# Two mixtures behind an attention on one core: waits reordered in both mixtures and the last unit, and one column's weight sums moved behind its first form

## The chip, the cores and the metric

One NeuronCore of a Trainium2 chip. The metric is the device time of one execution in microseconds, as the median of several runs.

## The reference

Attention with linear cost, a gated product, and a mixture of four experts, all in fp32:

```python
q_s = softmax(q, over head_dim);  k_s = softmax(k, over seq)      # each sum + 1e-09
x = q_s @ (k_s^T @ v), heads joined                                # 2304 x 512
h = ((x @ w1) * (x @ w2)) @ w3 @ w_out                             # "the first mixture"
p = domain_probs / sum(domain_probs)
out = sum over e of p[:, e] * (relu(h @ W1[e]) @ W2[e])            # the experts, 4 of 1024
```

## The kernel before

Every fp32 product is made of three matmuls on values split in a high and a low half (`three`: high x high, high x low, low x high), six matmuls of 128x384 for a *product* over two blocks of the contraction. The 2x2 block products of both mixtures are made by a scheme with seven products (Strassen and Winograd): from the weights seven *forms* (A11, A12, S4, A22, S1, S2, S3) and from the activations seven (B11, B21, T1 to T4, B22). Each form has a high half (`form_hi` on ACT, the first line of `weight_form` on POOL) and a low half (`form_lo`, DVE or POOL; the second line of `weight_form`). S1 to S4 are sums of quarters of the weights, which POOL makes in `weight_sums` (L360 to L365) from `stage`, into which SP loads one column of weights; T1 to T4 are differences, made by `t_form` (L864) on DVE or POOL.

**Stages.** (1) w3 and w_out are multiplied together, and the attention is computed (up to about 120 us). (2) The first mixture: 24 units, 8 columns m of the weights times 3 pairs pb of blocks of 384 tokens. (3) The experts: 16 groups of weights times 3 pairs, 48 units; two by two they run in a loop, the first and the last six are written out. (4) The output goes out as it becomes final.

**A unit of the first mixture.** PE (`mix_slot` of the tensor engine) issues A11(n), A22(n-1), S4(n-1), S2(n), A12(n), then eight output tiles of unit n-1 (`mix_out`, 3 matmuls each, on three PSUM banks in turn), S1(n), S3(n). A11, S2, S3 and A22 go one after the other onto the same bank; between them ACT takes snapshots of it (`snapshot`, L552), and DVE adds these to other banks: c22 (L895), a_first (L927, named c11 for PE), a_second (L935). `gate` (L912) multiplies, `gate_lo` (L918) makes the low half that `mix_out` reads. From the second column on the eight output tiles are added to `whole` by DVE (`mix_add`, L944); tile t + 3 of PE needs the bank of tile t, so it waits for that add. DVE's order in such a unit is c22, gate, a_second, gate, two gate_lo, a_first, eight adds.

**A unit of the experts.** PE (`slot`) issues A11, then A22 and S4 of the unit before (`behind`), S2, six output tiles of 512 columns (`project`), A12, S1, S3. ACT and DVE make c11, c12, c22 and c21, the relu's high half (`relu_hi`, L603, ACT) and low half (`relu_lo`, L962, DVE) into `hT`, which is single: its first token half is read by tiles 0 to 2 and its second by tiles 3 to 5. `add_out` (L1000, L1002) scales and adds the tiles.

**What sets the order.** Each engine runs its own list in order; semaphores are waited for with `wait_ge`. The lists are written out by hand. So an instruction that waits holds up all behind it on its engine. At the entry to the experts each list also has the forms of the new activations between its steps (`t_form(4, T4)` stands for pair 4 mod 3, second round).

POOL made the sums of column 1 as soon as the attention left it free, and the forms of that column when PE had used those of column 0:

```python
            for m in range(1, KF - 2):
                weight_sums(m)
                for form in MADE:
                    weight_form(m, form)
                mix_rows(m)
```

Of the kernel before, what the change touches and what calls it, by code (L numbers as in the profile page):

```python
# [13 lines left out]
def attention_then_two_mixtures(nc, q, k, v, moe_w12, moe_w3t, moe_w_out, probs, exp_w1, exp_w2, out):  # L14
# [7 lines left out]
    KF = F // P  # L22
# [95 lines left out]
    with ExitStack() as ctx:  # L118
# [213 lines left out]
        def _(pool):  # L332
# [37 lines left out]
            def weight_form(m, form):  # L370

                of = sums[:, SUM_OF[form]] if form in SUM_OF else WHOLE_OF[form]
                to = uf_of(m)
                if m == KF - 1:
                    pool.wait_ge(w_split, KF - 2)
                elif m:
                    pool.wait_ge(prod[form], users_of(m - 2 if m == KF else m - 1))
                nc.gpsimd.tensor_scalar(to[:, form, HI], of, 1.0, 0.0, ALU.mult, ALU.add).then_inc(pool_hi, 1)  # L378
                pool.wait_ge(pool_hi, m * 7 + MADE.index(form) + 1)
                nc.gpsimd.tensor_tensor(to[:, form, LO], of, to[:, form, HI].bitcast(F32), ALU.subtract).then_inc(form_ready[form], 1)  # L380
# [58 lines left out]
            query_norm(5)  # L439
            for m in range(1, KF - 2):  # L440
                weight_sums(m)
# [41 lines left out]
        def _(act):  # L483
# [124 lines left out]

            def slot_begin(e, par, ahead=True):

                n = e + NM
                act.wait_ge(prod[S3], n)
                snapshot(2, X_BANK[1 - par])
                if ahead:
                    act.wait_ge(prod[A11], n + 1)
                    snapshot(0, X_BANK[par])
                act.wait_ge(c22_ready, n)
# [4 lines left out]
                relu_hi(C12, 0, 1, Z_BANK)  # L622
                if ahead:
                    act.wait_ge(prod[S2], n + 1)
                    snapshot(1, X_BANK[par])

# [142 lines left out]
            relu_c11(0)  # L769
            form_hi(4, T4)  # L770
            slot_begin(1, 1)
            form_hi(5, B11)
            form_hi(5, B21)
            form_hi(5, T1)
            form_hi(5, T2)
# [8 lines left out]
            with act.Fori(1, NG // 2 - 1) as gp:  # L784
                for s in range(1, 2 * NPB + 1):
                    slot(gp * (2 * NPB) + s, s % 2)
            for s in range(1, 2 * NPB):
                slot(NE - 2 * NPB + s, s % 2)
            slot_begin(NE, 0, ahead=False)

        @block.vector
        def _(dve):
# [152 lines left out]

            def mix_slot(n, ahead=True):

                mix_c22(n - 1)
                gate(n - 1, 0)
                a_second(n - 1)  # L950
                gate(n - 1, 1)
                gate_lo(n - 1, 0)
                gate_lo(n - 1, 1)
                if ahead:
                    a_first(n)
                if n > NPB:
                    mix_add(n - 1)

# [156 lines left out]
            t_form(4, T1)  # L1115
            t_form(4, T2)
            t_form(4, T4)
            mix_slot(NM, ahead=False)
            nc.vector.memset(token[:, 0:1], 0.0).then_inc(acc_added, O0)
# [5 lines left out]
            t_form(5, T1)  # L1125
            add_out(1, 0, 0, True, 0, 2)
            form_lo(4, T3)
            add_out(1, 0, 0, True, 2, 3)
            t_form(5, T2)
            add_out(1, 0, 0, True, 3, 4)  # L1130
            t_form(5, T4)
            add_out(1, 0, 0, True, 4, 6)
            form_lo(5, T2)
            begin_c(1)
            form_lo(4, T4)
            finish_c(2, 0)
            t_form(5, T3)
# [11 lines left out]
            with dve.Fori(1, NG // 2 - 1) as gp:  # L1149
                for s in range(1, 2 * NPB + 1):  # L1150
# [3 lines left out]
                    begin_c(e)  # L1154
            for s in range(1, 2 * NPB + 1):
                e = NE - 2 * NPB + s
                finish_c(e, s % 2)
                add_out(e, (s - 1) % NPB, NG // 2 - 1, False)
                if s < 2 * NPB:
                    begin_c(e)  # L1160

        @block.tensor
        def _(pe):
# [182 lines left out]

            def project(e):

                for t in range(PAIR_TILES):
                    th, col = t // TT, (t % TT) * P  # L1350
# [20 lines left out]

            def slot(e, gi, pb, par, ahead=True):

                n, now = e + NM, X_BANK[par]
                pb_past, g_past = (pb - 1) % NPB, gi - 1 if pb == 0 else gi
                if ahead:
                    operands(gi, pb, A11, B11)
                    product(uf, A11, B11, pb, now, True)
                behind(n, g_past, pb_past, X_BANK[1 - par])
                if ahead:  # L1380
                    operands(gi, pb, S2, T2)
                    pe.wait_ge(snapped[0], n + 1)
                    product(uf, S2, T2, pb, now, False)
                if pb_past == 0:
                    pe.wait_ge(u2_ready, g_past + 1)
                project(e)
                if ahead:
                    operands(gi, pb, A12, B21)
                    product(uf, A12, B21, pb, Y_BANK, True)
                    operands(gi, pb, S1, T1)  # L1390
                    product(uf, S1, T1, pb, Z_BANK, True)
                    operands(gi, pb, S3, T3)
                    pe.wait_ge(snapped[1], n + 1)
                    product(uf, S3, T3, pb, now, False)

# [109 lines left out]
            with pe.Fori(0, NG // 2 - 1) as gp:  # L1505
                for s in range(1, 2 * NPB + 1):
                    slot(gp * (2 * NPB) + s, gp * 2 + s // NPB, s % NPB, s % 2)
            for s in range(1, 2 * NPB):
                slot(NE - 2 * NPB + s, NG - 2 + s // NPB, s % NPB, s % 2)
            slot(NE, NG, 0, 0, ahead=False)  # L1510


# [45 lines left out]
```

## Time and profile before

| | |
|---|---|
| three runs | 1133.59, 1135.00, 1135.19 us, median 1135.0 |
| the profiled execution | 1133.92 us |
| its span, first to last instruction | 1131.8 us |
| granted clock of TensorE | 1.00 |
| busy: PE, PE weight loads | 1116.3, 1018.1 us |
| busy: DVE, POOL, ACT | 696.3, 393.7, 318.5 us |

The 2.1 us between the span and the execution's time lie around the program. Times in the trace count from the start of the span. A row of the timeline has start, duration, engine, line, operation, output and input, and in brackets how long the engine was idle before it and who ended that. Records of matmuls are longer than the 0.17 us at which they follow each other, and their ends are modelled: their starts tell PE's pace.

### The profile page before, as it was taken

How to read it: one execution, taken by the hardware profiler on the slowest of the kernel's cores; microseconds unless marked ns; L12 is line 12 of the kernel's file. 1: busy time of each engine (PE TensorE's matmuls, PEld its weight loads, DVE VectorE, ACT ScalarE, POOL GpSimd, SP SyncE). 2: the span in 40 equal slices, each digit the busy share in tenths (PEclk: the TensorE clock that was granted, in tenths of full speed). 3: DMA queues.
4: the chain of work that ended last, by engine and by line, in shares of the span. 5: the costliest groups of instructions: out<-in, count | busy, mean ns of one | idle time of the engine just before them, and what ended most of it. 6: DMA issues, size and time to landing. Idle time of an engine off the chain costs nothing.

```text
span 1131.8 us, 16686 instructions
## 1 busy us (share of the span) xinstructions
PE 1116.3 (99%) x6160; PEld 1018.1 (90%) x6160; DVE 696.3 (62%) x1085; ACT 318.5 (28%) x641; POOL 393.7 (35%) x509
## 2 busy tenths in 40 slices
PE   8999999999999999999999999999999999999998
PEld 7877999999999989889999899998899998899997
DVE  6779667676678875555555555555555555555555
ACT  5788621212214331122221122211122211222211
POOL 1582332344353843324223132341323422224210
PEclk9999999999999999999999999999999999999999
DMA  7840000000000101001000010010100101001012
GB/s 291 315 159 1 20 10 10 19 20 19 19 20 1 56 1 38 20 19 37 19 19 21 16 37 19 19 37 0 37 19 19 37 0 37 19 19 37 1 56 112
DMA packets 12604, 46.76 MB, mean 41 GB/s; under 512 B 1552, under 2 KB 1552, under 8 KB 11536
## 3 DMA queue, kind: packets, MB, share of 16 engines
q1 hardware_dynamic: 12560, 46.18, 11.6%
q8 instruction: 27, 0.44, 0.2%
q14 instruction: 17, 0.14, 0.0%
HBM read 41.46 MB, written 4.72 MB: 41 GB/s over the span
## 4 chain that ended last, share of the span: by engine, by line
PE 93%; DVE 3%; issue 1%; POOL 1%; ACT 1%; DMA 1%; SPq 0%; DVEq 0%; ACTq 0%
PE bank L1166 31%; PE bank L1167 30%; PE bank L1168 30%; PE bank L1210 1%; DVE whole L944 1%; PE bank L1236 1%; POOL qb L342 1%; DMA wout_raw<-in_moe_w_out 1%; PE bank L1223 1%; DVE qsum L831 0%; PE bank L1195 0%; DVE xf L874 0%; DVE xf_raw L864 0%; DVE acc L1000 0%; POOL qb L349 0%
## 5 line engine op out<-in xcount | busy, mean ns | idle before, releaser
L1166 PE MATMUL bank<-xf,uf 128*128 128x384 f32 x966 | 324.4, 336 | 5.8 <-issue 2.2
L1168 PE MATMUL bank<-xf,uf 128*128 128x384 f32 x966 | 323.4, 335 | 0.0
L1167 PE MATMUL bank<-xf,uf 128*128 128x384 f32 x966 | 323.1, 334 | 0.0
L1002 DVE SCALAR_TENSOR_TENSOR acc<-bank,pg,acc 128x512 f32<-128x512 f32 x270 | 202.7, 751 | 169.5 <-PE bank L1168 169.4
L603 ACT ACTIVATE hT<-bank 128x384 fp32r<-128x384 f32 x192 | 94.2, 490 | 508.1 <-DVE bank L974 439.0
L1168 PE MATMUL bank<-u,hT 128*128 128x512 f32 x576 | 225.0, 391 | 0.0
L1167 PE MATMUL bank<-u,hT 128*128 128x512 f32 x576 | 224.9, 391 | 0.0
L1166 PE MATMUL bank<-u,hT 128*128 128x512 f32 x576 | 224.2, 389 | 0.2 <-issue 0.2
L1166 PEld LDWEIGHTS bank<-xf,uf 128*128 128x128 f32 x966 | 181.3, 188 | 11.1 <-issue 5.9
L1167 PEld LDWEIGHTS bank<-xf,uf 128*128 128x128 f32 x966 | 181.4, 188 | 1.8
L1168 PEld LDWEIGHTS bank<-xf,uf 128*128 128x128 f32 x966 | 181.3, 188 | 0.0
L552 ACT ACTIVATE snap<-bank 128x384 f32<-128x384 f32 x216 | 105.9, 491 | 227.4 <-PE bank L1168 227.4
L962 DVE SCALAR_TENSOR_TENSOR hT<-bank,hT 128x384 fp32r<-128x384 f32 x192 | 107.1, 558 | 99.0 <-ACT hT L603 94.4
L378 POOL TENSOR_SCALAR uf<-stage 128x256 fp32r<-128x256 f32 x69 | 29.5, 428 | 386.0 <-PE bank L1168 385.9
L1168 PEld LDWEIGHTS bank<-u,hT 128*128 128x128 f32 x576 | 108.1, 188 | 22.6
L1166 PEld LDWEIGHTS bank<-u,hT 128*128 128x128 f32 x576 | 108.2, 188 | 22.3 <-issue 0.5
L1167 PEld LDWEIGHTS bank<-u,hT 128*128 128x128 f32 x576 | 108.1, 188 | 21.6
L895 DVE TENSOR_TENSOR bank<-bank,snap 128x384 f32<-128x384 f32 x72 | 40.8, 566 | 79.3 <-ACT snap L552 76.8
L944 DVE TENSOR_TENSOR whole<-bank,whole 128x384 f32<-128x384 f32 x168 | 85.7, 554 | 0.2 <-PE bank L1168 0.2
L380 POOL TENSOR_TENSOR uf<-sums,uf 128x256 fp32r<-128x256 f32 x92 | 68.0, 740 | 7.7
L378 POOL TENSOR_SCALAR uf<-sums 128x256 fp32r<-128x256 f32 x92 | 38.3, 416 | 58.2 <-PE bank L1168 58.2
L1166 PE MATMUL bank<-g,wf 128*128 128x384 f32 x168 | 58.1, 346 | 0.0
(106 smaller groups left out, 1186.3 us busy)
## 6 DMA issues: line engine op xcount, KB each, us to landing
stage<-in_exp_w SPq DMA_DIRECT2D x16, 512.0 KB, 3.3
u_raw<-in_exp_w SPq DMA_DIRECT2D x15, 512.0 KB, 3.3
kT<-in_k SPq DMA_DIRECT2D x4, 1152.0 KB, 8.3
qb<-in_q SPq DMA_DIRECT2D x6, 768.0 KB, 6.9
out<-acc SPq DMA_DIRECT2D x18, 256.0 KB, 2.0
vb<-in_v SPq DMA_DIRECT2D x4, 1024.0 KB, 5.7
stage<-in_moe_w SPq DMA_DIRECT2D x8, 512.0 KB, 3.3
stage<-in_moe_w3t SPq DMA_DIRECT2D x4, 512.0 KB, 3.4
```

Source lines behind the costliest of these rows:

```text
L342: nc.gpsimd.tensor_tensor(raw, raw, qmax[i % 2][:].unsqueeze(2).broadcast_to((P, TT * H, D)), ALU.subtract).then_inc(q_shifted, 1)
L378: nc.gpsimd.tensor_scalar(to[:, form, HI], of, 1.0, 0.0, ALU.mult, ALU.add).then_inc(pool_hi, 1)
L380: nc.gpsimd.tensor_tensor(to[:, form, LO], of, to[:, form, HI].bitcast(F32), ALU.subtract).then_inc(form_ready[form], 1)
L552: nc.scalar.activation(snap[:, i, :], ps[:, 0:TB], ACT.Copy).then_inc(snapped[i], 1)
L603: nc.scalar.activation(hT[:, HI, j, th, :], ps[:, 0:TB], ACT.Relu).then_inc(hi_done[blk], 1)
L895: nc.vector.tensor_tensor(W_BANK[:, 0:TB], Z_BANK[:, 0:TB], snap[:, 2, :], ALU.add).then_inc(c22_ready, 1)
L944: nc.vector.tensor_tensor(to, O_BANK[(MIX_TILES * n + t) % TT][:, 0:TB], to, ALU.add).then_inc(mix_added, 1)
L962: nc.vector.scalar_tensor_tensor(hT[:, LO, j, th, :], ps[:, 0:TB], 0.0, hT[:, HI, j, th, :].bitcast(F32), ALU.max, ALU.subtract).then_inc( ...
L1002: nc.vector.scalar_tensor_tensor(acc[:, tile, :], O_BANK[t % TT], scale, acc[:, tile, :], ALU.mult, ALU.add).then_inc(acc_added, 1)
L1166: nc.tensor.matmul(ps, w_hi_, x_hi_, start=start, stop=False, skip_group_check=onto)
L1167: nc.tensor.matmul(ps, w_hi_, x_lo_, start=False, stop=False, skip_group_check=onto)
L1168: return nc.tensor.matmul(ps, w_lo_, x_hi_, start=False, stop=stop, skip_group_check=onto)
```

## The change

1. POOL: the first form (A11) of column 1 is made first and the column's four sums behind it. For that `weight_form` waits for the column's load itself, in every column.
2. DVE, first mixture: the eight adds stand ahead of a_first, in every unit that has adds.
3. Entry to the experts: on DVE c22 of the last unit goes ahead of `t_form(4, T4)`, one more output tile ahead of `form_lo(4, T3)`, and `form_lo(4, T4)` ahead of `form_lo(5, T2)`; on ACT `form_hi(4, T4)` goes behind the steps of slot 1 and two other forms.
4. The last two slots are one piece of their own on PE, ACT and DVE. PE issues three output tiles of unit 47, S3, A12, S1 and A22 of unit 48, the other three tiles, S4, and the last six tiles; there is no empty slot with only A22 and S4 ahead of the last tiles.

```diff
             def weight_form(m, form):
 
+                pool.wait_ge(u1_in, (m + 1) * 16)
...
-            for m in range(1, KF - 2):
+            weight_form(1, A11)
+            weight_sums(1)
+            for form in MADE[1:]:
+                weight_form(1, form)
+            mix_rows(1)
+            for m in range(2, KF - 2):
...
             relu_c11(0)
-            form_hi(4, T4)
             slot_begin(1, 1)
             form_hi(5, B11)
             form_hi(5, B21)
+            form_hi(4, T4)
...
-            for s in range(1, 2 * NPB):
+            for s in range(1, 2 * NPB - 1):
                 slot(NE - 2 * NPB + s, s % 2)
-            slot_begin(NE, 0, ahead=False)
+            slot_begin(NE - 1, 1)
+            act.wait_ge(prod[S3], NM + NE)
+            snapshot(2, X_BANK[1])
+            relu_c11(NE - 1)
+            act.wait_ge(prod[A22], NM + NE)
+            relu_hi(C21, 1, 0, X_BANK[1])
+            act.wait_ge(c22_ready, NM + NE)
+            act.wait_ge(out_ready, (NE - 1) * PAIR_TILES)
+            relu_hi(C22, 1, 1, W_BANK)
+            act.wait_ge(c12_ready, NM + NE)
+            relu_hi(C12, 0, 1, Z_BANK)
...
-            def mix_slot(n, ahead=True):
-
-                mix_c22(n - 1)
+            def mix_slot(n, ahead=True, added=False):
+
+                if not added:
+                    mix_c22(n - 1)
                 gate(n - 1, 0)
                 a_second(n - 1)
                 gate(n - 1, 1)
                 gate_lo(n - 1, 0)
                 gate_lo(n - 1, 1)
+                if n > NPB:
+                    mix_add(n - 1)
                 if ahead:
                     a_first(n)
-                if n > NPB:
-                    mix_add(n - 1)
...
             t_form(4, T2)
+            mix_c22(NM - 1)
             t_form(4, T4)
-            mix_slot(NM, ahead=False)
+            mix_slot(NM, ahead=False, added=True)
...
-            add_out(1, 0, 0, True, 0, 2)
+            add_out(1, 0, 0, True, 0, 3)
             form_lo(4, T3)
-            add_out(1, 0, 0, True, 2, 3)
+            add_out(1, 0, 0, True, 3, 4)
             t_form(5, T2)
-            add_out(1, 0, 0, True, 3, 4)
+            add_out(1, 0, 0, True, 4, 5)
             t_form(5, T4)
-            add_out(1, 0, 0, True, 4, 6)
-            form_lo(5, T2)
+            add_out(1, 0, 0, True, 5, 6)
             begin_c(1)
             form_lo(4, T4)
+            form_lo(5, T2)
             finish_c(2, 0)
...
+            finish_c(NE - 1, 1)
+            add_out(NE - 1, NPB - 2, NG // 2 - 1, False, 0, TT)
+            begin_c(NE - 1)
+            c22_part(NM + NE)
+            relu_lo(C21, 1, 0, X_BANK[1], NE)
+            add_out(NE - 1, NPB - 2, NG // 2 - 1, False, TT)
+            relu_lo(C22, 1, 1, W_BANK, NE)
+            dve.wait_ge(snapped[1], NM + NE)
+            c12_part(NM + NE)
+            relu_lo(C12, 0, 1, Z_BANK, NE)
+            add_out(NE, NPB - 1, NG // 2 - 1, False)
...
+            def last_slots():
+
+                n, e, gi, pb, now = NM + NE - 1, NE - 1, NG - 1, NPB - 1, X_BANK[1]
+                operands(gi, pb, A11, B11)
+                product(uf, A11, B11, pb, now, True)
+                behind(n, gi, pb - 1, X_BANK[0])
+                operands(gi, pb, S2, T2)
+                pe.wait_ge(snapped[0], n + 1)
+                product(uf, S2, T2, pb, now, False)
+                project(e, 0, TT)
+                operands(gi, pb, S3, T3)
+                pe.wait_ge(snapped[1], n + 1)
+                product(uf, S3, T3, pb, now, False)
+                operands(gi, pb, A12, B21)
+                product(uf, A12, B21, pb, Y_BANK, True)
+                pe.wait_ge(lo_done[C12], e)
+                operands(gi, pb, S1, T1)
+                product(uf, S1, T1, pb, Z_BANK, True)
+                operands(gi, pb, A22, T4)
+                pe.wait_ge(snapped[2], n + 1)
+                product(uf, A22, T4, pb, now, False)
+                project(e, TT)
+                operands(gi, pb, S4, B22)
+                pe.wait_ge(c22_ready, n + 1)
+                product(uf, S4, B22, pb, Z_BANK, False)
+                project(NE)
```

How the lists move, at three places. On POOL, behind the last `query_norm` of the attention (`qb_85`), where `uf<-stage` is a form of a plain quarter and `uf<-sums` one of a sum. Before:

```order
L349 TENSOR_TENSOR qb_85<-qb_85,qrec_102 128x1536
L360 TENSOR_TENSOR sums<-stage 128x256
L361 TENSOR_TENSOR sums<-stage 128x256
L363 TENSOR_TENSOR sums<-sums,stage 128x256
L365 TENSOR_TENSOR sums<-stage,sums 128x256
L378 TENSOR_SCALAR uf<-stage 128x256
L380 TENSOR_TENSOR uf<-stage,uf 128x256
```

Now:

```order
L349 TENSOR_TENSOR qb_85<-qb_85,qrec_102 128x1536
L379 TENSOR_SCALAR uf<-stage 128x256
L381 TENSOR_TENSOR uf<-stage,uf 128x256
L360 TENSOR_TENSOR sums<-stage 128x256
L361 TENSOR_TENSOR sums<-stage 128x256
L363 TENSOR_TENSOR sums<-sums,stage 128x256
L365 TENSOR_TENSOR sums<-stage,sums 128x256
```

The two instructions of form A11 now stand ahead of the four sums, and with them the wait for the last product that reads the form of column 0.

On DVE, in a unit of the first mixture (`whole_56` is the pair's accumulator, `a_sb` what a_first and a_second write). Before:

```order
L912 TENSOR_TENSOR bank<-bank,a_sb 128x384
L918 TENSOR_TENSOR g<-bank,g 128x384 x2
L927 TENSOR_TENSOR a_sb<-bank,snap 128x384
L944 TENSOR_TENSOR whole_56<-bank,whole_56 128x384 x8
L895 TENSOR_TENSOR bank<-bank,snap 128x384
```

Now:

```order
L926 TENSOR_TENSOR bank<-bank,a_sb 128x384
L932 TENSOR_TENSOR g<-bank,g 128x384 x2
L958 TENSOR_TENSOR whole_56<-bank,whole_56 128x384 x8
L941 TENSOR_TENSOR a_sb<-bank,snap 128x384
L909 TENSOR_TENSOR bank<-bank,snap 128x384
```

The eight adds stand directly behind the second gate_lo, and a_first between them and the next unit's c22.

On DVE at the entry to the experts, from the second tile of expert unit 1 on (`xf1_50` are low halves of pair 4, `xf2_51` of pair 5, `acc_58` the scaled output tiles, `bank2<-bank2` c11). Before:

```order
L1000 TENSOR_SCALAR acc_58<-bank6,pg_109 128x512
L874 TENSOR_TENSOR xf1_50<-xf_raw1_53,xf1_50 128x768
L1000 TENSOR_SCALAR acc_58<-bank7,pg_109 128x512
L864 TENSOR_TENSOR xf_raw2_54<-whole2_57,xf_raw2_54 128x768
L1000 TENSOR_SCALAR acc_58<-bank5,pg_109 128x512
L864 TENSOR_TENSOR xf_raw2_54<-whole2_57,xf_raw2_54 128x768
L1000 TENSOR_SCALAR acc_58<-bank6,pg_109 128x512
L1000 TENSOR_SCALAR acc_58<-bank7,pg_109 128x512
L874 TENSOR_TENSOR xf2_51<-xf_raw2_54,xf2_51 128x768
L974 TENSOR_TENSOR bank2<-bank2,snap_63 128x384
L962 SCALAR_TENSOR_TENSOR hT_68<-bank2,hT_68 128x384
L874 TENSOR_TENSOR xf1_50<-xf_raw1_53,xf1_50 128x768
```

Now:

```order
L1015 TENSOR_SCALAR acc_58<-bank7,pg_109 128x512
L888 TENSOR_TENSOR xf1_50<-xf_raw1_53,xf1_50 128x768
L1015 TENSOR_SCALAR acc_58<-bank5,pg_109 128x512
L878 TENSOR_TENSOR xf_raw2_54<-whole2_57,xf_raw2_54 128x768
L1015 TENSOR_SCALAR acc_58<-bank6,pg_109 128x512
L878 TENSOR_TENSOR xf_raw2_54<-whole2_57,xf_raw2_54 128x768
L1015 TENSOR_SCALAR acc_58<-bank7,pg_109 128x512
L989 TENSOR_TENSOR bank2<-bank2,snap_63 128x384
L977 SCALAR_TENSOR_TENSOR hT_68<-bank2,hT_68 128x384
L888 TENSOR_TENSOR xf1_50<-xf_raw1_53,xf1_50 128x768
L888 TENSOR_TENSOR xf2_51<-xf_raw2_54,xf2_51 128x768
L909 TENSOR_TENSOR bank4<-bank3,snap_63 128x384
```

The first low half (`form_lo(4, T3)`) is one output tile later, and the one of pair 4 behind c11 (`form_lo(4, T4)`) has lost its predecessor of pair 5 (`form_lo(5, T2)`), which now stands between it and c22.

## Rows read from the trace of the kernel before

**Rows 1.** The page of the kernel before: busy time, share, instructions.
```profile
PE 1116.3 (99%) x6160; PEld 1018.1 (90%) x6160; DVE 696.3 (62%) x1085; ACT 318.5 (28%) x641; POOL 393.7 (35%) x509
```

**Rows 2.** Timeline of PE, 84.5 to 94.2 us: start, duration, instruction, [idle before].
```profile
94.14 0.41 PE L1166 MATMUL bank<-xf,uf 128*128 128x384 f32 x1 [2.22 <-issue]
```

**Rows 3.** Timeline of DVE, 87 to 104 us.
```profile
87.61 1.34 DVE L864 TENSOR_TENSOR xf_raw<-whole 128x768 f32<-128x768 f32 x1
...
93.09 0.94 DVE L874 TENSOR_TENSOR xf<-whole,xf 128x768 fp32r<-128x768 f32 x1
...
99.97 0.94 DVE L864 TENSOR_TENSOR xf_raw<-whole 128x768 f32<-128x768 f32 x1
...
103.66 0.56 DVE L895 TENSOR_TENSOR bank<-bank,snap 128x384 f32<-128x384 f32 x1
```

**Rows 4.** Timeline of POOL, 60 to 175 us.
```profile
87.42 0.72 POOL L360 TENSOR_TENSOR sums<-stage 128x256 f32<-128x256 f32 x1
...
91.03 1.32 POOL L365 TENSOR_TENSOR sums<-stage,sums 128x256 f32<-128x256 f32 x1
121.55 0.99 POOL L378 TENSOR_SCALAR uf<-stage 128x256 fp32r<-128x256 f32 x1 [29.19 <-PE bank L1168]
122.62 1.32 POOL L380 TENSOR_TENSOR uf<-stage,uf 128x256 fp32r<-128x256 f32 x1
127.72 0.41 POOL L378 TENSOR_SCALAR uf<-sums 128x256 fp32r<-128x256 f32 x1 [3.78 <-PE bank L1168]
...
143.52 0.74 POOL L365 TENSOR_TENSOR sums<-stage,sums 128x256 f32<-128x256 f32 x1
```

**Rows 5.** Timeline of DVE: adds of a steady and of the last unit; slot 23.
```profile
147.19 4.08 DVE L944 TENSOR_TENSOR whole<-bank,whole 128x384 f32<-128x384 f32 x8
...
362.73 0.56 DVE L895 TENSOR_TENSOR bank<-bank,snap 128x384 f32<-128x384 f32 x1
...
379.76 4.16 DVE L944 TENSOR_TENSOR whole<-bank,whole 128x384 f32<-128x384 f32 x8 [0.17 <-PE bank L1168]
```

**Rows 6.** Timeline of PE: the fourth output tile of the steady unit; slot 23.
```profile
147.57 0.34 PE L1168 MATMUL bank<-g,wf 128*128 128x384 f32 x1
147.79 0.44 PE L1166 MATMUL bank<-g,wf 128*128 128x384 f32 x1
148.07 0.34 PE L1167 MATMUL bank<-g,wf 128*128 128x384 f32 x1
...
363.62 0.33 PE L1166 MATMUL bank<-xf,uf 128*128 128x384 f32 x1
```

**Rows 7.** Waits, 146 to 311 us: who for whom, total, times, longest.
```profile
DVE bank L895 <- ACT snap L552: 28.4, 14, 2.1
...
PEld bank L1166 <- DVE whole L944: 3.0, 15, 0.2
```

**Rows 8.** Timeline of PE, 125 to 131 us.
```profile
128.51 0.33 PE L1166 MATMUL bank<-xf,uf 128*128 128x384 f32 x1
```

**Rows 9.** Timeline of PE at the entry to the experts.
```profile
375.74 0.45 PE L1166 MATMUL bank<-xf,uf_last 128*128 128x384 f32 x1 [0.33 <-DVE bank L895]
...
386.96 0.44 PE L1166 MATMUL bank<-xf,uf 128*128 128x384 f32 x1 [0.52 <-ACT snap L552]
...
404.23 0.45 PE L1166 MATMUL bank<-xf,uf 128*128 128x384 f32 x1 [1.20 <-DVE xf L874]
```

**Rows 10.** Timeline of DVE at the entry to the experts.
```profile
387.17 0.56 DVE L895 TENSOR_TENSOR bank<-bank,snap 128x384 f32<-128x384 f32 x1
...
393.85 2.63 DVE L874 TENSOR_TENSOR xf<-xf_raw,xf 128x768 fp32r<-128x768 f32 x1
...
400.77 0.94 DVE L874 TENSOR_TENSOR xf<-xf_raw,xf 128x768 fp32r<-128x768 f32 x1
...
403.23 0.95 DVE L874 TENSOR_TENSOR xf<-xf_raw,xf 128x768 fp32r<-128x768 f32 x1
```

**Rows 11.** Timeline of PE in the last unit.
```profile
1117.62 0.41 PE L1166 MATMUL bank<-xf,uf 128*128 128x384 f32 x1 [0.67 <-ACT snap L552]
...
1120.12 0.47 PE L1166 MATMUL bank<-u,hT 128*128 128x512 f32 x1 [0.18 <-issue]
```

More of the change, by code:

```diff
@@ L607, in relu_c11, with slot_begin @@
                 relu_hi(C11, 0, 0, Y_BANK)
-            def slot_begin(e, par, ahead=True):
+            def slot_begin(e, par):
                 n = e + NM
@@ L613, in slot_begin @@
                 snapshot(2, X_BANK[1 - par])
-                if ahead:
-                    act.wait_ge(prod[A11], n + 1)
-                    snapshot(0, X_BANK[par])
+                act.wait_ge(prod[A11], n + 1)
+                snapshot(0, X_BANK[par])
                 act.wait_ge(c22_ready, n)
@@ L622, in slot_begin @@
                 relu_hi(C12, 0, 1, Z_BANK)
-                if ahead:
-                    act.wait_ge(prod[S2], n + 1)
-                    snapshot(1, X_BANK[par])
+                act.wait_ge(prod[S2], n + 1)
+                snapshot(1, X_BANK[par])
             def slot(e, par):
@@ L1154, in _ @@
                     begin_c(e)
-            for s in range(1, 2 * NPB + 1):
+            for s in range(1, 2 * NPB - 1):
                 e = NE - 2 * NPB + s
@@ L1158, in _ @@
                 add_out(e, (s - 1) % NPB, NG // 2 - 1, False)
[L1159 to L1160 removed]
+                begin_c(e)
+            finish_c(NE - 1, 1)
[9 more added lines that the diff above has]
+            add_out(NE, NPB - 1, NG // 2 - 1, False)
         @block.tensor
@@ L1345, in operands, with project @@
                 pe.wait_ge(f_ready[pb][of], 2)
-            def project(e):
-                for t in range(PAIR_TILES):
+            def project(e, t0=0, t1=PAIR_TILES):
+                for t in range(t0, t1):
                     th, col = t // TT, (t % TT) * P
@@ L1370, in behind, with slot @@
                 product(uf, S4, B22, pb, Z_BANK, False)
-            def slot(e, gi, pb, par, ahead=True):
+            def slot(e, gi, pb, par):
                 n, now = e + NM, X_BANK[par]
                 pb_past, g_past = (pb - 1) % NPB, gi - 1 if pb == 0 else gi
-                if ahead:
-                    operands(gi, pb, A11, B11)
-                    product(uf, A11, B11, pb, now, True)
+                operands(gi, pb, A11, B11)
+                product(uf, A11, B11, pb, now, True)
                 behind(n, g_past, pb_past, X_BANK[1 - par])
[L1380 to L1383, printed above, removed]
+                operands(gi, pb, S2, T2)
+                pe.wait_ge(snapped[0], n + 1)
+                product(uf, S2, T2, pb, now, False)
                 if pb_past == 0:
@@ L1386, in slot @@
                 project(e)
[L1387 to L1394, printed above, removed]
+                operands(gi, pb, A12, B21)
[7 more added lines that the diff above has]
+                n, e, gi, pb, now = NM + NE - 1, NE - 1, NG - 1, NPB - 1, X_BANK[1]
+                operands(gi, pb, A11, B11)
+                product(uf, A11, B11, pb, now, True)
+                behind(n, gi, pb - 1, X_BANK[0])
+                operands(gi, pb, S2, T2)
+                pe.wait_ge(snapped[0], n + 1)
+                product(uf, S2, T2, pb, now, False)
+                project(e, 0, TT)
+                operands(gi, pb, S3, T3)
+                pe.wait_ge(snapped[1], n + 1)
+                product(uf, S3, T3, pb, now, False)
+                operands(gi, pb, A12, B21)
+                product(uf, A12, B21, pb, Y_BANK, True)
+                pe.wait_ge(lo_done[C12], e)
+                operands(gi, pb, S1, T1)
+                product(uf, S1, T1, pb, Z_BANK, True)
+                operands(gi, pb, A22, T4)
[6 more added lines that the diff above has]
+                project(NE)
             pe.wait_ge(warm_zeroed, 1)
@@ L1507, in _ @@
                     slot(gp * (2 * NPB) + s, gp * 2 + s // NPB, s % NPB, s % 2)
-            for s in range(1, 2 * NPB):
+            for s in range(1, 2 * NPB - 1):
                 slot(NE - 2 * NPB + s, NG - 2 + s // NPB, s % NPB, s % 2)
-            slot(NE, NG, 0, 0, ahead=False)
+            last_slots()
 _INS = ["q", "k", "v", "moe_w12", "moe_w3t", "moe_w_out", "probs", "exp_w1", "exp_w2"]
```

## The prediction

> **What bounds the kernel.** I read the page first: TensorE (PE) is busy for 1116.3 of the 1131.8 us [rows 1], at a granted clock of 1.00 (2.4 GHz). Idle time of the other engines is worth nothing by itself, and no matmul is removed. All that can be won are the 15.5 us in which PE waits, and time in which it runs on but slower than one 128x384 matmul per 0.17 us. So the second step was PE's own waits, looked up in the timeline one by one, with the question which other engine ended each. The change touches four places.
>
> The first is the 2.22 us ahead of the first matmul of the first mixture (94.14) [rows 2]. It is put down to "issue", but PE needs the low half of form B11 there, the DVE operation that starts at 93.09 and takes 0.94 [rows 3]: it ends 0.11 before PE starts. DVE works without a break from 87.61 on, and its four sums (L864) take until 93.09, 5.48 us. The same four for the next pair, from 99.97 to 103.66, take 3.69. The difference is POOL: it makes the second column's sums from 87.42 to 92.35, 0.72 us for the first and 1.32 for the last, where a later one takes 0.74 [rows 4].
>
> The second hides in no idle row. In each steady unit of the mixture the fourth output tile needs the bank from which DVE adds the first tile. DVE makes a_first ahead of the adds, so that these start at 147.19 [rows 5], and PE's matmuls around it start 0.22 and 0.28 apart instead of 0.17, a loss of 0.15 [rows 6]. PE's weight loads waited for that add 15 times in the 165 us from 146 on, 3.0 us in all [rows 7]; a part of it lies under the matmul before.
>
> The third is the entry to the experts, three waits: 0.33 (for c22), 0.52 (for a snapshot) and 1.20 (for the low half of T4) [rows 9]. The fourth is the last unit: 0.67 and 0.18 idle [rows 11]. A start after idle time costs more than its idle time: consecutive matmul records overlap by 0.16 (0.33 long, 0.17 apart), and the first one is 0.08 to 0.11 longer.
>
> **Part 1, POOL's sums.** Taken away at 87.42, they leave DVE its 3.69 instead of 5.48: the low half of B11 comes 1.79 earlier and PE starts at 92.35, behind the end of the keys' matmuls at 91.92 (94.14 - 2.22). From there to 120 DVE and PE wait for each other, so the start carries through. Price of an unforeseen second wait: nothing at best, all 1.79 at worst. In the new place the chain on POOL is form A11 (121.55 to 123.94 [rows 4]), then four sums. Alone they take 3.1, beside DVE 4.9 as at 87.42, so they end at 127.0 to 128.9. The next form, S2, started at 127.72 [rows 4], so it is up to 1.2 late; PE needs it about 4 us later than that (four products of 1.04 after 128.51 [rows 8]), and the later forms and the DMA for column 2 have more room. What they do cost is DVE: low halves T1 to T4 of the third pair now stand beside them. At (5.48 - 3.69) / 4 = 0.45 more each, T3 ends near 128.3 instead of 126.9; its product started at 128.51 [rows 8]. T2 is just about due. I take 0.1 (0 to 0.6). **Part 1: -1.7.**
> Which engine pays is not told by the row at 87.42, where both did. The Trainium skill ("SBUF — State Buffer", "Who interferes with whom") says that a DVE instruction with two SBUF inputs and a GpSimd one that reads SBUF exclude each other for a whole instruction. By that rule T3 could come three sums late, 0.6 past its product, and this part would give 1.2 instead of 1.7; the measured 1.79 for four pairs speaks for less than full exclusion on DVE's side.
> The added waits of weight_form cost nothing: for column 0 they ride on instructions that had none, elsewhere POOL waits for PE anyway (29.19 and 3.78 [rows 4]).
>
> **Part 2, adds ahead of a_first.** The adds of slots 4 to 23, 20 units, start right behind the gate. The last unit of the mixture already is of this form (no a_first there): its first add waited for PE, not the reverse (0.17 before 379.76 [rows 5]), and no stretched step stands in PE's records of that unit. So 20 x 0.15 = 3.0 (from 0, should PE's step have another cause, to 3.2). a_first itself comes 4.5 us later, but its result is used only by the next unit, and DVE then idles ahead of c22: 28.4 us in 14 units, 2.0 each [rows 7]. One exception: in slot 23 DVE goes from three low halves straight to c22 at 362.73, ending 0.33 ahead of the product that needs it (363.62, S4) [rows 5, 6]. The adds follow PE, so a_first now pushes this by 0.45: 0.2 us of new wait, 0.3 with the slow start. **Part 2: -2.7.**
>
> **Part 3, entry to the experts.** (a) c22 goes in front of t_form(4, T4), so PE's wait at 375.74 goes: 0.33 + 0.16 overlap + 0.1 slow start = 0.6. DVE's a_first, now late, leaves the last adds tight: 0.1 back. -0.5. (b) ACT takes the snapshot ahead of form T4; PE's wait at 386.96 (0.52, with overlap and slow start 0.8) goes. But the next product needs c22, which starts on DVE at 387.17 [rows 10] behind form_lo(4, T1), and nothing there moves: it ends at 387.73, and PE would want it at 387.3. What is late next takes two thirds: -0.25. (c) form_lo(4, T4) at 403.23 [rows 10] stood behind form_lo(5, T2) and a form_lo(4, T3) that POOL's low halves beside it stretched to 2.63 us. Now T2 (at 400.77, 0.9) is behind it and T3 is taken once POOL is nearly through: T4 ends about 1.3 earlier, so of PE's 1.20 + 0.16 hardly 0.1 is left. Behind it c22 has one more low half in front and comes only 0.4 earlier, which costs PE 0.3 of that again. -0.95 (from -0.4, if POOL stretches another operation instead, to -1.6). **Part 3: -1.7.**
>
> **Part 4, last unit.** The last products stand between the halves of project(47), so the snapshots and the chain c11, c22, c21 run under three output tiles (4.1 us each half). I walked it with the durations of the last unit: the snapshot behind S3 is done 1.4 us before PE comes to A22, c22 over 3 us before S4, C21's low half 3.8 us before the last project. ACT's relu of C22 now waits for out_ready of all six tiles, and C12's relu comes behind it: C12's low half is done 2.2 us after the last S4, and the fourth of the last six tiles asks for it 4.1 us after. So both waits go: 0.67 + 0.16, 0.18 + 0.16, and twice 0.08 [rows 11] = 1.3 (from 0.9). The tail (last add, its DMA) is the same. **Part 4: -1.3.**
>
> **Sum**: 1.7 + 2.7 + 1.7 + 1.3 = 7.4 us. Against the profiled execution (1133.92 for a span of 1131.8) that gives 1126.5; the median of the three runs is 1135.0, 1.1 above it, so I forecast 1127.5. A measurement of this kernel tells about 0.2% (2.3 us) from no change.
>
> **Rivals.**
> 1. The steps of 0.22 and 0.28 in the units are not the adds' doing (a switch of weights, say). For it: no idle time is booked. Against: they sit at the one tile that reuses the first added bank, and the unit without a_first lacks them. Then 3.0 is missing: 1130.6. Chance 0.09.
> 2. The waits move rather than vanish: this and part 1 both fall through, because PE finds the next late operand at once (as in 3b). Then about 3 us remain, of which a run can show less than 2.3: 1132.5 to 1134. For it: DVE is 62% busy and in order. Against: its idle time behind the adds. Chance 0.05.
> 3. Slower: a_first behind the adds pushes c22 in every unit, as in slot 23. Price: its 0.46 to 0.55 per unit, 20 x 0.46 = 9.2 against 4.7 from the other parts: 1139.5. It decides where DVE's idle time before c22 is under 0.46 and c22 has no slack; the trace has this in one unit of 20. Chance 0.03.
> The forecast's case keeps 0.83.
>
> **Range and chances.** The best of every part (1.8, 2.9, 3.0, 1.4) is 9.1, the worst of the forecast's case (1.2, 2.3, 0.8, 0.9) is 5.2: from 1125.9 to 1129.8 on the median, and one more below if the runs lie like the profiled one. With rival 1 the range is 1124.8 to 1131.0. Faster by over 0.2%: 0.83 + 0.09 = 0.92. Within 0.2%: 0.05. Slower: 0.03.
>
> **What would show it.** PE idle about 10 us instead of 15.5; its first product of the mixture 0.4 behind the keys' matmuls; four L864 sums in 3.7 us; no 0.22 and 0.28 steps in the units, which repeat every 11.45 instead of 11.60 us; at the entry one wait of about 0.4 for c22 and a small one for T4; no wait in the last unit. The forecast is wrong if the unit still takes 11.60, or if PE waits for c22 in more than one unit of the mixture.

## The result, and the profile after

| | before | after |
|---|---|---|
| median (range) of 10 runs each | 1134.97 us (1133.56 to 1136.46) | 1131.15 us (1130.07 to 1132.13) |
| ratio, 95% interval | | 0.9966 [0.9958, 0.9974] |
| profiled execution, its span | 1133.92, 1131.8 us | 1130.66, 1128.1 us |

The change gains 3.8 us where 7.4 were forecast: the direction was right, and the time lies 0.15 us outside the range (1124.8 to 1131.0).

The page of the kernel after, busy times and the group of PE with most idle time ahead of it (busy, mean ns; idle before):

```profile
PE 1113.7 (99%) x6160; PEld 1020.3 (90%) x6160; DVE 699.7 (62%) x1085; ACT 318.3 (28%) x641; POOL 394.9 (35%) x509
...
L1192 PE MATMUL bank<-xf,uf 128*128 128x384 f32 x966 | 324.5, 336 | 3.9 <-DVE bank L909 2.1
```

PE is idle for 14.4 us; it was 15.5 [rows 1], and 10 were forecast. PE's waits over the whole span say what is new (c22 is L909 now; who for whom, total, times, longest):

```profile
PE bank L1192 <- DVE bank L909: 3.4, 2, 2.1
...
PE bank L1192 <- ACT snap L558: 0.7, 1, 0.7
...
PE bank L1192 <- DVE xf L888: 0.5, 1, 0.5
PE bank L1192 <- issue: 0.4, 1, 0.4
```

Both kernels issue the same 6160 matmuls, so I set the start of each against the start of the same one before; the difference is the **lead** of the kernel after (how much earlier it is there). Timeline of PE after, the places at which the lead changes (start, duration, [idle before]):

```profile
92.24 0.41 PE L1192 MATMUL bank<-xf,uf 128*128 128x384 f32 x1 [0.44 <-issue]
...
146.94 0.34 PE L1192 MATMUL bank<-g,wf 128*128 128x384 f32 x1
147.12 0.34 PE L1193 MATMUL bank<-g,wf 128*128 128x384 f32 x1
...
359.71 0.44 PE L1192 MATMUL bank<-xf,uf 128*128 128x384 f32 x1
...
372.81 0.44 PE L1192 MATMUL bank<-xf,uf_last 128*128 128x384 f32 x1 [1.33 <-DVE bank L909]
...
376.22 0.44 PE L1192 MATMUL bank<-g,wf_last 128*128 128x384 f32 x1
...
387.00 0.41 PE L1192 MATMUL bank<-xf,uf 128*128 128x384 f32 x1 [2.07 <-DVE bank L909]
...
402.91 0.41 PE L1192 MATMUL bank<-xf,uf 128*128 128x384 f32 x1
```

| stretch | lead at its end | change | forecast |
|---|---|---|---|
| start to first matmul of the mixture (94.14 against 92.24) | 1.89 | +1.8, and 0.1 of noise at the start | 1.7 |
| units up to slot 22 | 4.15 | +2.3: 0.12 to 0.18 in each of 17 units, none in two; 0.1 lost between | 3.0 (20 units, one of them in slot 23) |
| slot 23 | 3.92 | -0.2: 0.36 lost at c22, 0.12 gained by its own unit | -0.3 |
| entry: c22 (372.81), first output tile (376.22) | 2.65 | **-1.3** | +0.5 |
| entry: snapshot | 3.36 | +0.7 | +0.8 |
| entry: c22 (387.00) | 1.06 | **-2.3** | -0.55 |
| entry: T4, then c22 (402.91) | 2.39 | +1.6, then -0.3 | +0.95 |
| last unit | 3.67 | +1.25 | 1.3 |

Nearly all of the lead that is lost goes in two waits for c22 within 15 us. Timeline of DVE there after (L878 is `t_form`, L888 `form_lo`), where the three forms of L878 are T1, T2 and T4 of pair 4 and L888 is T1's low half:

```profile
368.30 1.46 DVE L878 TENSOR_TENSOR xf_raw<-whole 128x768 f32<-128x768 f32 x1
369.89 2.39 DVE L878 TENSOR_TENSOR xf_raw<-whole,xf_raw 128x768 f32<-128x768 f32 x1
372.20 0.55 DVE L909 TENSOR_TENSOR bank<-bank,snap 128x384 f32<-128x384 f32 x1
372.67 1.50 DVE L878 TENSOR_TENSOR xf_raw<-whole,xf_raw 128x768 f32<-128x768 f32 x1
...
383.69 2.69 DVE L888 TENSOR_TENSOR xf<-xf_raw,xf 128x768 fp32r<-128x768 f32 x1
386.30 0.55 DVE L909 TENSOR_TENSOR bank<-bank,snap 128x384 f32<-128x384 f32 x1
```

And POOL in the same time:

```profile
368.21 0.74 POOL L381 TENSOR_TENSOR uf<-stage,uf 128x256 fp32r<-128x256 f32 x1
368.90 2.56 POOL L399 TENSOR_TENSOR xf<-whole,xf 128x768 fp32r<-128x768 f32 x1
...
372.63 0.73 POOL L381 TENSOR_TENSOR uf<-sums,uf 128x256 fp32r<-128x256 f32 x1
...
383.17 2.39 POOL L416 TENSOR_TENSOR u<-u_first,u 128x1024 fp32r<-128x1024 f32 x1
```

Such a form takes DVE 0.95 us alone. Each of the four started on DVE while an instruction of POOL was running, and each ended 0.8 us after that instruction's end: POOL's ends are 368.95, 371.46, 373.36 and 385.56, the forms' 369.76, 372.28, 374.17 and 386.38. It is so in every trace of this case: 155 forms of this size (128x768) started on DVE while an instruction of POOL had 0.15 us or more to go, 11 of them before and 12 after, and all ended 0.80 to 0.82 us behind it. The instructions with an input in PSUM (c22, the gates, the adds) take 0.54 to 0.57 in all traces, whatever POOL does. Before, T1's forms met POOL in the other order. DVE before, t_form(4, T1) and form_lo(4, T1), and POOL's low half of the experts' first output weights:

```profile
371.75 0.95 DVE L864 TENSOR_TENSOR xf_raw<-whole 128x768 f32<-128x768 f32 x1
...
386.31 0.95 DVE L874 TENSOR_TENSOR xf<-xf_raw,xf 128x768 fp32r<-128x768 f32 x1
```

```profile
386.36 3.17 POOL L415 TENSOR_TENSOR u<-u_first,u 128x1024 fp32r<-128x1024 f32 x1
```

There DVE came 0.05 us ahead, and it was POOL that paid (3.17 against 2.39). **Theory A**: whoever starts second waits for the first one's end; the change moved DVE and POOL by different amounts, so that DVE became the second one, ahead of c22. **Theory B**: the new places of the steps alone make c22 late, whatever POOL does.

### The profile page after: what moved, and what is told of

Read it like the earlier page. It is cut to its first block, busy times and chain, and to the rows that moved or that the text cites. A ratio compares the mean times of both kernels' runs of the same rounds, so it can differ in the third digit from the quotient of the medians.

```text
span 1128.1 us, 16828 instructions
## 1 busy us (share of the span) xinstructions
PE 1113.7 (99%) x6160; PEld 1020.3 (90%) x6160; DVE 699.7 (62%) x1085; ACT 318.3 (28%) x641; POOL 394.9 (35%) x509
## 4 chain that ended last, share of the span: by engine, by line
PE 93%; DVE 3%; POOL 1%; issue 1%; ACT 1%; DMA 1%; SPq 0%; DVEq 0%; ACTq 0%
PE bank L1192 31%; PE bank L1194 30%; PE bank L1193 30%; PE bank L1236 1%; DVE whole L958 1%; PE bank L1262 1%; POOL qb L342 1%; DMA wout_raw<-in_moe_w_out 1%; PE bank L1249 1%; DVE qsum L845 0%; PE bank L1221 0%; DVE xf L888 0%; DVE xf_raw L878 0%; POOL qb L349 0%; DVE kneg L823 0%
## 5 line engine op out<-in xcount | busy, mean ns | idle before, releaser
L909 DVE TENSOR_TENSOR bank<-bank,snap 128x384 f32<-128x384 f32 x72 | 40.7, 565 | 69.6 <-ACT snap L558 68.3
```

The costliest lines, as they stand in the source:

```text
L909: nc.vector.tensor_tensor(W_BANK[:, 0:TB], Z_BANK[:, 0:TB], snap[:, 2, :], ALU.add).then_inc(c22_ready, 1)
```

## Experiments

Times of one group were taken on one chip, beside the kernel before on it. "Lead" is against the profiled kernel before.

**The parts alone** (kernel before: 1134.66).

Part 3 alone, with its new order of output tiles and low halves at the entry:

```diff
+            mix_c22(NM - 1)
             t_form(4, T4)
-            mix_slot(NM, ahead=False)
+            mix_slot(NM, ahead=False, added=True)
...
-            form_hi(4, T4)
             slot_begin(1, 1)
             form_hi(5, B11)
             form_hi(5, B21)
+            form_hi(4, T4)
```

> The kernel before with the edits at the entry to the experts alone (parts 1, 2 and 4 undone). Theory A (port): the edits themselves are sound; what cost 1.0 and 2.2 us in the changed kernel is that DVE's forms started there behind a POOL instruction that was already running, and that timing comes from the late a_first of slot 23. Then here t_form(4, T1) and T2 take 0.95 each, form_lo(4, T1) under 1.3, PE waits under 0.6 for c22 in slot 1, and the kernel is 1.0 to 1.8 us faster than before (0.9985 to 0.991). Rival B (the edits bring the wait): ACT's earlier snapshot lets POOL and PE run ahead; form_lo(4, T1) takes 2.4 or more here too and PE waits 2 us for c22: 0 to 1.5 us slower than before.

Measured: 1134.3, ratio 0.9993 [0.9981, 1.0004]: no clear change, and less than the 1.0 us expected at least. In the profile c22 ends earlier and its wait is gone (+0.5), but `t_form(4, T4)` starts 0.06 us behind POOL's form, and the first output tile waits for the gate behind it (-0.8). DVE, then POOL:

```profile
375.87 2.59 DVE L864 TENSOR_TENSOR xf_raw<-whole,xf_raw 128x768 f32<-128x768 f32 x1
```

```profile
375.81 1.83 POOL L398 TENSOR_TENSOR xf<-whole,xf 128x768 fp32r<-128x768 f32 x1
```

The snapshot gives +0.7 and T4 +1.4, the c22 behind them takes back 0.5 and 0.4. The entry's edits bring 0.9 of the 1.7 forecast even where nothing else moves.

Parts 1, 2 and 4, part 3 undone (the diff above, reversed, and the order of adds and low halves of before):

> The changed kernel with the old order at the entry to the experts (part 3 undone). Theory A: a_first is still late, so T1, T2 and now T4 stand ahead of c22, each stretched by POOL; PE waits about 2.5 to 3 us for c22 of the last unit of the mixture, and the whole is 2 to 3.5 us faster than before, no better than the changed kernel's 3.8. Rival B: the losses go with the edits, 1.8 + 2.0 + 1.2 = 5.0 us faster than before.

Measured: 1132.94, 0.9978 [0.9967, 0.9989], a gain of 1.7 where 2 to 3.5 were expected. The entry costs without part 3 too: c22 comes behind three forms, T1 1.51 and T2 2.38 us long, and PE waits 2.46 us for it. The loss is not part 3's making; part 3 makes it smaller.

Part 2 alone:

```diff
-                if ahead:
-                    a_first(n)
                 if n > NPB:
                     mix_add(n - 1)
+                if ahead:
+                    a_first(n)
```

> The kernel before with the eight adds ahead of a_first alone. Both theories: the units of the mixture give 20 x 0.13 less 0.35 in slot 23, PE is 2.2 us ahead at the end of unit 22. Theory A: from there t_form(4, T1), T2 and T4 stand beside POOL's forms, start 0.45 later against it, and c22 comes 2 us later than PE wants it: 0 to 1 us faster than before in all. Rival B: the entry goes as before, 2.2 us faster.

Measured: 1136.48, 1.0015 [1.0004, 1.0026], **slower** than before. A miss: 0 to 1 us less was expected. The units bring their 2.4 us and slot 23 takes 0.3; then T1 and T2 at the entry take 1.44 and 2.38 us, and PE waits 2.39 us for c22:

```profile
375.18 0.55 PE L1167 MATMUL bank<-xf,uf_last 128*128 128x384 f32 x1 [2.39 <-DVE bank L895]
```

That takes 2.1 us of the lead of 2.6. PE's matmuls behind it follow each other at 0.32 us for a while and take 1.5 more (the last section), the snapshot and c22 of the next unit 0.8. So the kernel is slower by the wait and by the slow matmuls behind it, not by the wait alone. What a part is worth depends on where its lead lets DVE and POOL meet.

Part 1 alone:

```diff
+            weight_form(1, A11)
+            weight_sums(1)
+            for form in MADE[1:]:
+                weight_form(1, form)
+            mix_rows(1)
-            for m in range(1, KF - 2):
+            for m in range(2, KF - 2):
```

> The kernel before with POOL's sums of column 1 behind form A11 alone. Both theories: four t_forms in 3.7 us, PE starts the mixture 1.8 us earlier and nothing is given back beside the sums' new place: 1.6 to 1.9 us faster (0.9985). Rival: the sums' new place costs T2 and T3 0.3 or more, 1.2 us.

Measured: 1131.97, 0.9971 [0.9962, 0.9981]. Lead 1.8 (net of noise at the start) at the first product, and no less at 146 us, past the sums' new place. It falls by 0.3 in the steady units behind that, but so it does with part 3 alone and with part 4 alone, whose steady units are those of before: there too most units take 11.61 to 11.63 us, and in the profiled kernel before 11.60. Across the mixture a lead is good to 0.3 only. The median gains 2.7, more than the trace; the last section says why.

**Who comes first** (kernel before: 1134.33). The changed kernel, each with one move. The changed kernel itself was not run again in this group; its profiled span of 1128.1 us is a better measure beside these four than its median of 1131.15, which holds executions with a lower granted clock of TensorE (last section; without them 1130.7).

```diff
                 pool.wait_ge(pool_u2, gi + 1)
+                if first:
+                    pool.wait_ge(f_ready[1][T1], 2)
                 nc.gpsimd.tensor_tensor(u2[:, LO]
```

> The changed kernel, with POOL's low half of the first output weights started only behind DVE's form_lo(4, T1). Theory A (a DVE operation with both inputs in SBUF that starts while a POOL one runs is held until that one is over; the order 'DVE first' costs DVE nothing): form_lo(4, T1) takes 0.95 us instead of 2.69, c22 of the next unit ends 1.7 us earlier, the wait of 2.1 us that PE has there falls to 0.4 to 0.6, and POOL's operation takes more than 1.9 us; the time is 1.0 to 1.8 us under the changed kernel's 1131.15, so 1129.4 to 1130.1. Theory B (the wait comes from the place of the form ahead of c22, whatever POOL does; the 2.69 us are ACT's or a transfer's doing): form_lo(4, T1) stays at 2.5 us or more, the wait at 2 us, and the time within 0.4 us of 1131.15.

Measured: 1129.09, 0.9956 [0.9941, 0.9971]. DVE's instructions and their places are those of the changed kernel; only POOL waits. Timelines of DVE and POOL:

```profile
383.17 0.95 DVE L890 TENSOR_TENSOR xf<-xf_raw,xf 128x768 fp32r<-128x768 f32 x1
384.04 0.56 DVE L911 TENSOR_TENSOR bank<-bank,snap 128x384 f32<-128x384 f32 x1
```

```profile
384.27 2.39 POOL L418 TENSOR_TENSOR u<-u_first,u 128x1024 fp32r<-128x1024 f32 x1 [1.69 <-DVE xf L890]
```

The low half takes 0.95 instead of 2.69, and PE waits 0.33 us for c22 instead of 2.07. Theory B needed 2.5 us or more: it falls. (The time is 0.3 below the range expected.)

```diff
             begin_c(0)
-            form_lo(4, T1)
             dve.wait_ge(pchain, 4)
             finish_c(1, 1)
+            form_lo(4, T1)
             t_form(5, T1)
```

> The changed kernel, with DVE's form_lo(4, T1) moved from ahead of the first finish_c to behind it. Both theories: c22 no longer stands behind a stretched form, and PE's wait of 2.1 us at 384.6 us goes to 0.5 or less. Theory A as well: form_lo(4, T1) at its new place takes 0.95 us if POOL's form starts behind it and over 2 us if it starts inside one, and that costs nothing, because PE needs T1 12 us later. The waits for T4 behind it return in part, since PE arrives 2 us earlier (0.2 to 0.8 us). Time 1129.2 to 1130.0. If the wait of 2.1 us were only moved (c22 late for another reason), 1131.1.

Measured: 1128.92, 0.9951 [0.9936, 0.9966]: the wait at 385 us is gone. The time is 0.3 below the range expected. The next meeting shows at once, `t_form(5, T1)` on DVE 0.19 us behind a form of POOL:

```profile
388.34 2.60 DVE L878 TENSOR_TENSOR xf_raw<-whole 128x768 f32<-128x768 f32 x1
```

```profile
388.15 1.96 POOL L399 TENSOR_TENSOR xf<-whole,xf 128x768 fp32r<-128x768 f32 x1 [0.96 <-ACT xf L555]
```

The adds behind it are late, and PE waits 0.7 us for one.

```diff
             t_form(4, T1)
-            t_form(4, T2)
             mix_c22(NM - 1)
+            t_form(4, T2)
             t_form(4, T4)
```

> The changed kernel, with c22 of the last mixture unit one place earlier still, between t_form(4, T1) and t_form(4, T2). c22's inputs are there from about 370.0 us (the snapshot behind S3, which ends at 369.1). Theory A (t_form(4, T2) is held by POOL's form, which ran 368.90 to 371.46): c22 ends near 370.6, the wait of 1.3 us at 371.2 goes, t_form(4, T2) ends with POOL's form plus 0.95, at 372.4 to 373.0, and the gates, 0.3 to 0.8 us earlier than now, let through the first output tile: its wait grows to 0.7 to 1.2 us. Net 0.4 to 0.8 us under 1131.15. If instead the place of c22 is not what PE waits for (its snapshot or S1 late), the wait of 1.3 us stays to over a half and the time within 0.3 us of 1131.15.

Measured: 1129.65, 0.9963 [0.9949, 0.9976]. c22 no longer stands behind T2, the wait of 1.33 is gone, the first output tile waits 0.8 for the gate, as expected. PE then reaches the unchanged low half of T1 (2.76 us here) and waits 2.15 us for the c22 behind it. DVE:

```profile
369.73 0.57 DVE L909 TENSOR_TENSOR bank<-bank,snap 128x384 f32<-128x384 f32 x1 [0.25 <-ACT snap L558]
...
382.60 2.76 DVE L888 TENSOR_TENSOR xf<-xf_raw,xf 128x768 fp32r<-128x768 f32 x1
```

Both moves:

> Both moves of the last two kernels together. Theory A: the gains add up but for what the entry's later waits take back: 1128.4 to 1129.6 us. If they share one wait (the one only puts the other off), no better than the better of the two.

Measured: 1128.39, 0.9946 [0.9932, 0.9961]. In the profiles they add up: the span is 2.4 us under the changed kernel's, with one move alone 1.4 and 0.9. The 0.7 us wait for an add stays (`t_form(5, T1)` again 2.60).

**How far this goes** (kernel before: 1135.32; another chip than the last group's, so differences of some tenths between the two groups say little).

```diff
             finish_c(1, 1)
-            form_lo(4, T1)
             t_form(5, T1)
             add_out(1, 0, 0, True, 0, 3)
+            form_lo(4, T1)
             form_lo(4, T3)
```

> Both moves of the last kernel, but form_lo(4, T1) three output adds further back still, so that t_form(5, T1) follows finish_c directly. In the last kernel t_form(5, T1) started at 387.40 us, 0.18 behind a form of POOL, and took 2.60 us; PE waited 1.12 us for the adds behind it. Theory A: t_form(5, T1) now starts ahead of POOL's form (386.5 against 387.2) and takes 0.95 us, the wait of 1.12 goes, some 0.3 may come back at T1 or T4: 0.6 to 1.1 us under the last kernel's 1128.39, so 1127.3 to 1127.8. Rival (the adds wait for PE's first output tiles and their ring anyway): within 0.3 us of 1128.39.

Measured: 1128.18, 0.9933 [0.9916, 0.995]. Now `t_form(5, T1)` starts ahead of POOL's form, takes 0.95, and POOL pays; the wait for the add is gone. DVE:

```profile
386.85 0.95 DVE L878 TENSOR_TENSOR xf_raw<-whole 128x768 f32<-128x768 f32 x1
387.71 0.74 DVE L1015 TENSOR_SCALAR acc<-bank,pg 128x512 f32<-128x512 f32 x1
```

The median is 0.2 lower than with both moves, where 0.6 at least was expected, and the span 0.2 longer (1125.9 against 1125.7): no gain, because PE waits 0.6 for T4's low half instead.

```diff
             mix_c22(NM - 1)
             t_form(4, T2)
-            t_form(4, T4)
             mix_slot(NM, ahead=False, added=True)
+            t_form(4, T4)
```

> As the kernel before it in this set, and t_form(4, T4) put behind the last mixture's gates and adds, so that the first output tile does not wait for it (1.15 us at 375.1 in the last kernel, of which the form is 0.96). Theory: that wait falls to about 0.3 us, and the adds end 0.8 us earlier, with T4 behind them before form_lo(4, T2); c11 of the first unit keeps its distance to PE. 0.5 to 0.9 us under the kernel before it. Rival (T4 at its new place starts inside POOL's form of the output weights, takes 2 us or more and holds c11 and c22): no gain or a loss up to 1 us.

Measured: 1128.30, 0.9934 [0.9917, 0.9951], no gain. The wait at the tile goes, and the snapshot behind c11 takes its place with 0.76 us. Its neighbour on DVE shows how close a meeting can be:

```profile
380.12 0.96 DVE L888 TENSOR_TENSOR xf<-xf_raw,xf 128x768 fp32r<-128x768 f32 x1
```

```profile
380.26 1.73 POOL L413 TENSOR_SCALAR u<-u_first 128x1024 fp32r<-128x1024 f32 x1 [3.49 <-DMA u_first<-in_exp_w]
```

The same with a_first back in front of the adds in the last unit that has both (`if n == NM - 1`):

> The same, with a_first again ahead of the eight adds in the one unit 23 whose form A12 comes late (the 0.35 us that the change lost there). Expected: the 0.35 us step at 359 us goes; t_form(4, T1) follows the adds instead of a_first and starts at nearly the same time, so nothing else moves: 0.2 to 0.4 us under the kernel before it. Rival: the wait for a_first's operand holds the adds, which come off later by 0.6 us and hold the next c22 or form: no gain.

Measured: 1129.01, 0.9938 [0.9921, 0.9956]: a miss, 0.7 us over the last one. I had edited the wrong unit. The 0.2 us of slot 23 come from the a_first that slot 22 leaves late; they are still there. But DVE's forms stand 0.2 us later by the edit, and now POOL is 0.06 us ahead; DVE, then POOL:

```profile
380.33 1.80 DVE L888 TENSOR_TENSOR xf<-xf_raw,xf 128x768 fp32r<-128x768 f32 x1
```

```profile
380.27 1.06 POOL L413 TENSOR_SCALAR u<-u_first 128x1024 fp32r<-128x1024 f32 x1 [3.49 <-DMA u_first<-in_exp_w]
```

PE's wait for the snapshot grows from 0.76 to 1.6 us. One meeting, turned by 0.2 us, is worth 0.85. The six executions lie three at 1128.2 to 1128.7 and three at 1129.3 to 1129.6, all at a mean granted clock of 0.999 or more; that the meeting goes one way in the first three and the other in the rest is likely but not shown, since only one was profiled (1129.28).

The last unit alone (its new order of the last two units on PE, ACT and DVE; the rest is before):

> The kernel before with the last unit's reordering alone. By the prediction 1.3 us less (1133.4 to 1133.9 beside 1134.7); by the traces so far, where the end gained 1.1 to 1.2 us, the same. Rival (the last unit's gain depends on an earlier part): under 0.4 us. All other stretches of its profile are those of the kernel before.

Measured: 1134.09, 0.9982 [0.9971, 0.9994]; the last unit takes the lead from 0.4 to 1.65.

## Why the prediction was wrong

**Part 1 was right** in mechanism and size: 1.8 for 1.7. DVE's four sums take 0.95 each (from 87.51 on), and PE starts 0.44 us behind the keys' matmuls. The price in the new place, 0.1 forecast, does not show: DVE's low halves there are held too (two pairs of 2.44 us, from 121.85 and 124.68, against 1.89 and 1.81 before), but the lead stays at 1.87 to 1.89 from 94 to 146.

**Part 2 was right in mechanism, too large in size.** The steps of 0.22 and 0.28 are 0.18 now in 18 of the 19 units that had them, so rival 1 falls. The term 20 x 0.15 measured 2.3 up to slot 22 and 0.12 in slot 23. The twentieth unit had nothing to give (steps of 0.17 and 0.21 before), and one kept steps of 0.36 and 0.28, though its first add now waits for PE; why is open. I had taken one unit's steps [rows 6] for all 20 although the trace had each of them. The wait in slot 23 cost 0.36 for the 0.3 forecast. Rival 3 stayed out: no other unit of the mixture waits for c22.

**Part 4 was right**: 1.25 for 1.3, and the same alone.

**Part 3 failed, at step (a) and at step (b), and this is what the forecast missed.** (a) took c22's end as given by its place in DVE's list, with the forms ahead of it at the 0.95 of before. They took 1.46 and 2.39. The 0.33 us wait [rows 9] became 1.33, and T4's form behind c22 made the first tile late. In (b) the sentence that failed is that c22 "starts on DVE at 387.17 behind form_lo(4, T1), and nothing there moves". All of DVE there moves, since PE's lead of 3.9 us moves it, and POOL moves by another amount: its low half of the output weights by 3.2 (386.36 to 383.17), the form of T1 by 2.6 (386.31 to 383.69). A distance of 0.05 us in DVE's favour became 0.52 against it. (a) and (b), the snapshot's +0.7 with them, made -2.9 where +0.75 stood. Step (c) was too small: +1.3 net of the c22 behind it, for 0.95.

**The rule was weighed and set aside.** The four forms above end 0.8 us after POOL's instruction in every case: the second instruction is held for the rest of the first, not slowed. That is what the Trainium skill ("SBUF — State Buffer", "Who interferes with whom") states, with the order of issue deciding who blocks; this case's traces agree, in both directions. The prediction read the 1.79 us of [rows 3, 4] as less than full exclusion, and the row at 87.42 as one in which both engines paid. The rows say otherwise: POOL's first sum took its usual 0.72 and ended at 88.14, and DVE's form beside it ended at 88.95 (87.61 + 1.34), 0.8 behind; the three forms after it ended 0.81 or 0.82 behind a sum too. It cost 1.79 only because the sums are short (0.72 to 1.44). With long ones (2.56 and 2.39 beside these forms) the same rule costs up to 1.74 per meeting. At the entry I had charged such a meeting only where the trace of before already showed one [rows 10], as if a meeting stayed where it was.

**The chance** of rival 2, that waits move rather than vanish, was 0.05. It came in part, and the profile gave more for it: 3.9 us of lead were to run into a stretch in which DVE has six or more instructions without a gap, POOL as well, and PE waits for DVE twice and for ACT once. The range had a slip besides: with rival 1 and the worst of the other three parts (1.2, 0.8 and 0.9) its slow end is 1132.1, not 1131.0; as a range of that forecast it would have held the 1131.15, by the wrong mechanism.

The best kernels run here, the change with `form_lo(4, T1)` behind three adds and c22 behind T1 (1128.2 us) and the one with T4 behind the slot as well (1128.3), beat both: 0.9933 [0.9916, 0.995] of the kernel before.

## What to carry to other kernels

When a gain upstream shifts two engines that share something, cost the stretch behind it anew: list the long instructions of both there, ask which starts first after the shift, and price the whole remainder of the other one. Keep what TensorE waits for (c22) ahead of every instruction that can be held, and put the holdable ones where their result is due late. A margin of 0.05 us in the profile of before is no margin.

## What had not been expected of the hardware

**PE's clock falls after a long wait, in some executions.** The granted clock in stretches of 2 us (us, PE busy, PEclk), part 2 alone, behind the wait of 2.39 us that ends at 375.18:

```profile
376.00:378.00 2.00, 2.00 (x8) 0.50 0.00 0
```

and part 3 alone, behind the wait of 2.21 us that ends at 93.70 (the stretches follow each other):

```profile
94.00:96.00 2.00, 2.00 (x21) 0.70 0.00 0
...
96.00:98.00 2.00, 2.00 (x13) 0.50 0.00 0
```

0.50 is the lower of the two levels, 1.2 GHz; matmuls then follow each other at 0.32 us instead of 0.17 (from 97.26 to 97.58 in the second). In the profiles of before and after the clock stays at 1.00 behind waits of 2.22 and 2.07 us. Sorted by the mean granted clock of each execution:

| kernel | longest wait of PE behind 80 us | executions | clock 0.998 or less | median at 0.999 to 1.000 | median at 0.998 |
|---|---|---|---|---|---|
| before, first group | 2.2 | 35 | 22 (2 at 0.997: 1138.8) | 1133.5 | 1135.0 |
| part 2 alone | 2.4 and 2.2 | 12 | 12 (6 at 0.997: 1137.2) | none | 1135.6 |
| part 3 alone | 2.2 | 12 | 7 (1 at 0.997: 1138.0) | 1133.2 | 1134.4 |
| part 4 alone | 2.2 | 12 | 8 | 1132.3 | 1134.2 |
| parts 1, 2, 4 | 2.5 | 12 | 7 | 1131.9 | 1133.2 |
| after | 2.1 | 10 | 5 | 1130.7 | 1131.6 |
| c22 behind T1 | 2.1 | 7 | 3 | 1129.6 | 1131.1 |
| part 1 alone and the six others | 0.8 to 1.6 | 48 | 0 | | |

Kernels with a wait of 2.1 to 2.5 us show a lower clock in 64 of 100 executions, and those with none longer than 1.6 in none of 48. (Ahead of 80 us every kernel has a wait of 1.4.) At 0.998 the median is 1.0 to 1.9 us above the one at full clock (0.999 to 1.000); the three at 0.997 of the kernel before and of part 3 alone lie about 5 above it. That the wait brings the lower clock is inferred from this and from the two profiles above, in which the clock falls right behind one. It accounts for two differences: part 1 alone gains 2.7 in the median and 1.5 beside the kernel before at full clock (1131.97 against 1133.5), and the move of `form_lo(4, T1)` behind c22 gains 2.2 in the median and 1.7 at full clock (1128.9 against 1131.15 and 1130.7). It would also account for the median of before, which lay 1.1 us above its profile; the prediction noted that and did not ask about it. And it is a part of the best kernel's ratio of 0.9933: against the kernel before at full clock on that chip (1133.8) its 1128.2 is 0.995. Why one execution falls and the next does not is open; the length of the wait was not varied by itself.
